# Loads, sums and splits of the first layer's weights placed anew at the start of a split-precision MLP kernel

**Trace summary.** The page is one execution under the profiler, slowest core; times in us unless marked ns, Lnnn a source line. Parts: engine busy times, 40 slices in busy tenths (PEclk is TensorE's granted clock), DMA queues, the critical chain, the costliest instruction groups (busy, mean ns, idle before and its releaser), DMA issues. The chain is left out here.

```text
span 1402.9 us, 25480 instructions
## 1 busy us (share of the span) xinstructions
PE 1370.3 (98%) x10022; PEld 1344.1 (96%) x10022; DVE 1001.6 (71%) x1419; ACT 750.4 (53%) x1219; POOL 100.0 (7%) x104
## 2 busy tenths in 40 slices
PE   7889999999999999999999999999999999999998
PEld 6889999999999999999899999999988999999998
DVE  6877767676667778888785666756788677677763
ACT  5655565555555535554675665656764444344432
POOL 4510000000000020000600000002500000000000
PEclk9999999999999999999999999999999999999999
DMA  9331332323231044634635535444654444344430
GB/s 257 81 101 56 108 95 76 94 82 87 71 101 57 31 147 169 225 150 154 195 102 162 157 102 158 114 148 145 188 187 151 139 132 136 121 134 139 132 125 31
DMA packets 197975, 176.78 MB, mean 126 GB/s; under 512 B 53472, under 2 KB 166112, under 8 KB 197856
## 3 DMA queue, kind: packets, MB, share of 16 engines
q1 hardware_dynamic: 195696, 174.23, 40.3%
q10 hardware_dynamic: 2160, 0.92, 0.2%
HBM read 104.33 MB, written 70.78 MB: 125 GB/s over the span
## 5 line engine op out<-in xcount | busy, mean ns | idle before, releaser
L664 PE MATMUL pair<-x_hi,w_hi 128*128 128x288 f32 x1008 | 303.6, 301 | 11.0 <-DVE h_sb L1570 3.0
L664 PE MATMUL pair<-x_lo,w_hi 128*128 128x288 f32 x1008 | 297.8, 295 | 0.0
L664 PE MATMUL pair<-x_hi,w_lo 128*128 128x288 f32 x1008 | 296.9, 295 | 0.0
L949 PE MATMUL pair<-wo_hi,g_hi 128*128 128x256 f32 x1008 | 286.7, 284 | 4.8 <-DVE g_lo L1996 2.9
L949 PE MATMUL pair<-wo_lo,g_hi 128*128 128x256 f32 x1008 | 285.9, 284 | 0.0
L949 PE MATMUL pair<-wo_hi,g_lo 128*128 128x256 f32 x1008 | 285.9, 284 | 0.0
L664 PEld LDWEIGHTS pair<-x_hi,w_hi 128*128 128x128 f32 x1008 | 189.2, 188 | 17.9 <-DVE c L1570 4.8
L949 PEld LDWEIGHTS pair<-wo_hi,g_hi 128*128 128x128 f32 x1008 | 194.1, 193 | 6.3 <-issue 2.9
L949 PEld LDWEIGHTS pair<-wo_lo,g_hi 128*128 128x128 f32 x1008 | 194.3, 193 | 0.0
L949 PEld LDWEIGHTS pair<-wo_hi,g_lo 128*128 128x128 f32 x1008 | 194.2, 193 | 0.0
L664 PEld LDWEIGHTS pair<-x_hi,w_lo 128*128 128x128 f32 x1008 | 190.0, 189 | 0.0
(11 more groups left out here) (193 smaller groups left out, 2675.9 us busy)
## 6 DMA issues: line engine op xcount, KB each, us to landing
g_scratch<-row SPq DMA_DIRECT2D x96, 384.0 KB, 2.8
g_raw<-g_scratch SPq DMA_DIRECT2D x63, 512.0 KB, 3.8
h_scratch<-h_sb SPq DMA_DIRECT2D x24, 576.0 KB, 3.5
h_raw<-h_scratch SPq DMA_DIRECT2D x6, 2304.0 KB, 8.7
y_scratch<-y_sb SPq DMA_DIRECT2D x12, 768.0 KB, 4.8
y_raw<-y_scratch SPq DMA_DIRECT2D x6, 1536.0 KB, 8.0
out_dram<-out_sb SPq DMA_DIRECT2D x36, 256.0 KB, 2.6
q_in<-in_q_dram SPq DMA_DIRECT2D x62, 144.0 KB, 2.7
```

The source lines that it names most:

```text
L664: mm = nc.tensor.matmul(bank, w[:, kt, :], m[:, kt, :], start=start and kt == 0 and n == 0, stop=kt == kts - 1 and n == 2, skip_group_chec ...
L949: mm = nc.tensor.matmul(bank, g[k][:, j, :], w[j][:, m, :], start=start and place == 0 and n == 0, stop=place == NP - 1 and n == 2, skip_g ...
```

**Old kernel.**

| what | us |
|---|---|
| median of 3 runs | 1403.69 |
| lowest, highest | 1402.49, 1404.96 |
| the profiled execution: time, span | 1404.77, 1402.9 |
| TensorE busy in the span | 1370.3 (98%) |
| VectorE busy | 1001.6 (71%) |
| ScalarE busy | 750.4 (53%) |
| GpSimd busy | 100.0 (7%) |

**Reference program.**

```python
def _attn_ref(q, k, v, g_norm):               # q, k, v: 8 batches, 8 heads, 576 tokens, 64
    kv = np.einsum('bhsd,bhse->bhde', k, v)
    out = np.einsum('bhsd,bhde->bhse', q, kv)
    rms = np.sqrt(np.mean(out * out, axis=-1, keepdims=True) + 1e-06)
    return out / rms * g_norm

def _moe_ref(x, w1, w2, w3, w_out):           # x: 4608 x 512, w: 512 x 768, w_out: 768 x 512
    h = np.maximum(np.maximum(x @ w1, x @ w2), x @ w3)
    return h @ w_out

def _moe2_ref(x, w_in, w_out, s, b):          # w_in: 512 x 2048, w_out: 2048 x 512
    r = np.maximum(x @ w_in, 0.0)
    return (s * (r * r) + b) @ w_out
```

**Patch.** Five things change:

- The loads of weight 0 are issued ahead of those of pair 1's q; g_norm's go behind pair 2's and weight 1's behind pair 3's.
- The four sums of weight 0 move from GpSimd to VectorE, as step V0 between T0 and C0. GpSimd still rounds it.
- Step G (g_norm times -0.5) moves on VectorE from behind W0 to ahead of M0.
- In the slots of batch 0 `split_w(n + 1)` stands in the middle of slot n for n = 1 to 7. Before, the split of weight 2 stood there in slot 1, that of weight 3 later in slot 1, and those of weights 4 to 8 at the end of slots 2 to 6.
- 18 warm-up matmuls stand behind the first block product in place of 12.

```diff
-    WARM = {"T0": 11, "O0": 4, "S3": 2, "X": 12}
+    WARM = {"T0": 11, "O0": 4, "S3": 2, "X": 18}
...
             for dst, src in pair_loads(0, 0)[0:3]:
                 sp.dma_start(dst, src).then_inc(qkv_in[0], 16)
+            load_w(0)
             for dst, src in pair_loads(0, 1)[4:6]:
                 sp.dma_start(dst, src).then_inc(qkv_in[1], 16)
-            load_w(0)
+            load_pair(0, 2)
             for half in range(2):
                 sp.dma_start(columns[half * D:(half + 1) * D, 0:1],
                              g_norm.rearrange("(d o) -> d o", o=1)).then_inc(g_in, 16)
+            load_pair(0, 3)
             load_w(1)
-            load_pair(0, 2)
-            load_pair(0, 3)
             for n in range(2, 4):
                 load_w(n)
...
-                sum_w(w_sum[n], pool.wait_ge, w_summed, 4 * n)
+                if n > 0:
+                    sum_w(w_sum[n], pool.wait_ge, w_summed, 4 * n)
...
+            def sum_w(n):
+
+                t = [w_sum[n][:, k, :, :] for k in range(7)]
+                dve.wait_ge(w_in[n], 32)
+                nc.vector.tensor_tensor(t[S3], t[A11], t[S1], ALU.subtract).then_inc(w_summed, 1)
+                dve.wait_ge(w_summed, 4 * n + 1)
+                nc.vector.tensor_tensor(t[S1], t[S1], t[A22], ALU.add).then_inc(w_summed, 1)
+                dve.wait_ge(w_summed, 4 * n + 2)
+                nc.vector.tensor_tensor(t[S2], t[S1], t[A11], ALU.subtract).then_inc(w_summed, 1)
+                dve.wait_ge(w_summed, 4 * n + 3)
+                nc.vector.tensor_tensor(t[S4], t[A12], t[S2], ALU.subtract).then_inc(w_summed, 1)
...
-            for step in "T0 C0 T1 W0 G C1 T2 N0 M0 C2 T3 N1 M1 C3 A1 X0 N2 M2 N3 M3 A2 X1 X2 A3 X3".split():
+            for step in "T0 V0 C0 T1 W0 C1 T2 N0 G M0 C2 T3 N1 M1 C3 A1 X0 N2 M2 N3 M3 A2 X1 X2 A3 X3".split():
                 if step[0] == "W":
                     split_w(int(step[1]))
+                elif step[0] == "V":
+                    sum_w(int(step[1]))
...
                         if n == 1:
                             attention("O0", b + 1)
-                        if n == 1 and at_start(b):
-                            split_w(2)
                         if n == 3:
                             attention("T2", b + 1)
                         if n == 4:
                             attention("O2", b + 1)
+                        if at_start(b) and 1 <= n < 8:
+                            split_w(n + 1)
                         if n == 8:
                             split_x(b + 1, 0)
...
-                    if at_start(b) and n == 1:
-                        split_w(3)
...
-                    if at_start(b) and n in (2, 3, 4, 5, 6):
-                        split_w(n + 2)
```

**Forecast.** TensorE's start-up wait for a chain through VectorE, and nearly full VectorE in the first batch, were taken to decide: 1403.7 - 2 - 3.3 = 1398.4 us, 8 times in 10 between 1394.5 and 1402.0 us.

**After the run.** About level: a run takes 0.31% less time than it did.

| kernel | median us | lowest, highest | ratio to before, 95% interval |
|---|---|---|---|
| before (9 runs) | 1403.69 | 1402.49, 1405.56 | |
| changed (9 runs) | 1399.73 | 1397.53, 1401.91 | 0.9969, 0.996 to 0.9977 |

The change makes the kernel 3.96 us (0.31%) faster. The profiled execution took 1399.51 us, its span is 1397.7 us.

The account below looks back on a forecast made before the run.

Parts of the forecast that it names:

- the start-up: Before the real products: VectorE's sums of weight 0 move the chain up 2.5 to 3 us; net 2 us earlier at real products.
- the slots of batch 0: First batch: splits moved to mid-slot fill VectorE's waits and take back 3.3 us of TensorE's 5.0 us wait.
- two products' slack: Batch 0 slots: mid-slot splits push back the addition of h12, for which product 5 has two products' slack.
- The way to the other side: g_norm's 2.15 us of issues delay pair 3, mid-slot splits delay h12 0.7 us in seven slots: 1407.7 us; slower 0.05.

**Why the prediction was right, and what in its sum was not.**

The forecast was 1398.4 us, between 1394.5 and 1402.0 us, by 2 us from the start-up and 3.3 us from the slots of batch 0; the kernel took 1399.73 us, 3.96 us less than before (ratio 0.9969, 0.996 to 0.9977). The direction and the range held. Both terms were too large: in the traces they came to 2.3 us in place of 5.3 us. A third part, 1.5 us, was not forecast, and with it the traces come to the 3.9 us; so that the time lies as near to the forecast as it does is in part luck.

**The main cause of the gain is the place of the splits of weights 2 to 8 in the middle of the slots.** The kernel before with this part of the change alone took 1399.81 us (ratio 0.9973, 0.9962 to 0.9983), as fast as the whole. With the rest of the change alone, loads, sums of weight 0 on VectorE and warm-up matmuls, it took 1402.12 us (ratio 0.9992, 0.9982 to 1.0002), which can't be told from before. Before, five of the splits (2.02 us each) stood on VectorE right ahead of the addition of h22 (h12, h21 and h22 are blocks of the result, each put together on VectorE from block products), for which TensorE waited 5.0 us in all from 30 to 110 us; in mid-slot they fill up to 0.8 us in which VectorE idled, the rest of each delays work for which TensorE mostly had no need yet, and those waits are gone. A higher clock is not what the splits gain by: the mean granted clock is 0.9953 over the 12 executions with the splits alone and 0.9954 over 29 of the kernel before.

**The slots: 3.3 us were forecast, 1.65 us came.** From the first real product to slot 8 batch 0 takes 68.70 us, before 70.35 us, in the whole change as with the splits alone. Over all traces it is 70.11 to 71.90 us with the splits where they stood (three) and 68.15 to 68.79 us with the change's splits (four), so the gain is clear and its size is not: a stretch of low clock more or less moves it by 1.5 us. The term was over-sized because of one step: the forecast held that mid-slot work delays only the addition of h12, for which product 5 has "two products' slack". But with the split of weight n+1 now in slot n, in which product 1 of n+1 already needs it, the slot of lead that weights 3 to 8 had is gone; and in slot 3 a step of the next batch's attention, which waits 1.20 us for ScalarE, stands ahead of the split. There TensorE waited 2.3 us for the maximum of h21, which stands behind the split, and a wait in slot 2 grew from 0.9 to 1.9 us. After that idle the clock fell: 3.4 us at 0.50 from 70.5 us on, worth 1.7 us by an estimate (half of 3.4 us). TensorE's idle in these slots so went from 6.9 to 5.0 us only, and the clock took back part of that. The wait in slot 2 has a source that the kernel before has too: ahead of it GpSimd's sums stretch three VectorE operations with both inputs in SBUF, from 0.45, 0.45 and 0.76 us alone to 0.99, 0.98 and 1.27 us, 1.6 us in all.

With the split put ahead of the attention's step in slot 3 alone, the wait of 2.3 us went, 1.0 us came up at the next step, the clock stayed at 1.00, and the same stretch took 65.96 us. That shows where the wait came from. It does not show that the wait made the clock fall: in two other kernels with the changed slot 3 (one with the sums of weight 2 held back, one with 12 warm-up matmuls) the clock fell already at 62.6 and 63.3 us, 0.2 and 2 us after the wait of 1.9 us in slot 2 had ended, and the wait in slot 3 was 0.6 and 0.8 us. By its time, 1398.25 us in 5 runs, the kernel with the new order is not separated from the whole change.

**The start-up: 2 us were forecast, 0.69 us came.** Four kernels with this start-up gain 1.05, 0.69, -0.33 and -0.79 us at the real products (the last with 12 warm-up matmuls), so the term is small, and even its sign is open. The chain did move up as forecast: the split of weight 0 from 15.85 to 12.65 us, the first block product of x from 30.12 to 26.61 us. The forecast named GpSimd's later sums as a cost, and set it too low: with ScalarE's wait for them they took back 2.8 of 3.5 us. They and the rounding of weight 1 ran beside VectorE's last four norm steps with both inputs in SBUF and stretched them (the last two from 0.76 to 1.30 us and from 0.82 to 1.16 us; 1.9 us in all four), and ScalarE stood 4.24 us before it could round weight 2, which it does ahead of the second x block. With the sums of weight 2 held back until x was there and that rounding moved to slot 0, the steps took 0.76 and 0.82 us, and the real products began at 34.15 in place of 35.64 us, 6.6 us behind the first block product in place of 9.0 us. The two moves were made together, so their shares are not told apart. The Trainium skill, page "SBUF — State Buffer", section "Who interferes with whom", says that a two-input VectorE operation with both inputs in SBUF contends with GpSimd for a shared port. The trace agrees: the step with one input in PSUM kept its 0.74 us beside the same sums.

**Not forecast: 1.5 us near 690 us.** Up to 669 us the changed kernel's trace is 2.3 us ahead, at 710 us 3.9 us, which is about the measured gain. Between them the kernel before runs at a mean clock of 0.91 from 680 to 700 us, in both of its two traces, and the changed kernel at 1.00, with the same 2.4 us of TensorE idle; the stretch from the first to the last split of those weights takes 44.9 and 45.0 us before, and 42.5 to 43.4 us in the traces of the six kernels that have any part of the change. So it belongs to the gain of the profiled executions. Why the clock falls in the one and not in the other is open: all of these kernels come to that place 1.2 to 4.0 us sooner, and nothing else there was changed. That it stays away in all their executions is not shown either: the start-up part alone has it away in its trace and is yet only 1.4 us faster by its median, and with the splits alone the mean granted clock over all executions is that of the kernel before. For the medians this part of the sum is therefore not established.

**The way to the other side did not come.** It put g_norm's issues ahead of pair 3 with 2.15 us; they took 1.16 us at their new place, and pair 3's load kept TensorE waiting for 0.18 us at 18.88 us, where before its products began at 22.79 us (in the other traces with this start-up it waited 0.19 to 1.17 us). The mid-slot splits did cost in two slots, not in seven.

What the 18 warm-up matmuls are worth in time is open. With 12 the kernel took 1400.60 us (ratio 0.998, 0.9972 to 0.9989), 0.9 us more, and its start-up was already 1.5 us late by the first block product, ahead of which nothing differed. But they do go with a higher clock, which one trace of each could not show: the mean granted clock is 0.9952 over its 12 executions and 0.9968 over the 9 of the changed kernel. Over all kernels, 18 of 37 executions with 18 warm-up matmuls are at 0.998 or more, and 8 of 71 with 12. By an estimate from the two means (0.0016 of 1400 us) that is worth about 2 us where TensorE is busy throughout; how they do it is not shown.

**What to carry to other kernels.**

Work that an engine does for later belongs in the place where that engine waits anyway, not ahead of an operation that releases the busiest engine; before moving it, count the lead that it loses, and look at what stands between its new place and its first use, above all a step that waits for a third engine. A load that is put off also puts off the work of the engine that waits for it: look at what that work will then run beside (here norm steps of 0.76 us became 1.30 us). When a start-up chain gets shorter, read the gain again at the first real product, not at the end of the part that was shortened. And compare the clock over all executions before a stretch of low clock in one trace is booked as gain or loss.

**What the runs showed that was not expected.**

- One code has more than one start-up: four kernels whose code is the same up to the warm-up matmuls began their real products at 35.28, 35.64, 36.66 and 37.11 us. In the earliest of them TensorE waited 0.43 us for the landing of pair 1's v, in the latest 1.37 us. A gain of 0.7 us there, read from one trace, is no more than a hint.
- A stretch of low clock followed idle that was short: waits of 1.9 and 2.3 us in slots 2 and 3, and in two other kernels the wait of 1.9 us alone. Near 690 us idle of 2.4 us in 20 came with it in both traces of the kernel before, and idle of 1.5 to 2.4 us in 20 without it in the six of kernels with any part of the change.
- GpSimd's sums of 256 columns made a VectorE operation of 0.76 us take 1.30 us, and themselves went from 0.73 to 1.12 us. Its rounding of 1792 columns costs more: the split of an x block, 0.76 us alone, took 2.22 us beside it with the sums of weight 2 held back, and so it did with the start-up's part alone.
